# Three 32-byte gaps between tiles in SBUF, in a fused attention and feed-forward kernel

## What was changed

Three tiles of one column each become the columns of one tile, and three unused tiles of 8 float32 (32 bytes in each partition) are allocated: ahead of w1_hi, behind wo1_hi, and ahead of hidden_hi.

```diff
-        eps_col = sbuf("eps_col", [P, 1])
-        minus_half_eps = sbuf("minus_half_eps", [P, 1])
-        three_halves = sbuf("three_halves", [P, 1])
+        small = sbuf("small", [P, 3])
+        eps_col, minus_half_eps, three_halves = (small[:, i:i + 1] for i in range(3))
         tau_col = sbuf("tau_col", [P, 1])
         g_col = sbuf("g_col", [P, DC])
 
+        sbuf("gap_w1", [P, 8])
         w1_hi = sbuf("w1_hi", [P, DC, FF1], F32R)
         with ExitStack() as early:
             win_raw = sbuf("win_raw", [P, DC, FF1], F32, early)
         w1_lo = sbuf("w1_lo", [P, DC, FF1], F32R)
         wo1_hi = sbuf("wo1_hi", [P, F1, D], F32R)
+        sbuf("gap_wo1", [P, 8])
         wo1_lo = sbuf("wo1_lo", [P, F1, D], F32R)
...
         act_out = sbuf("act_out", [P, 2, TILE])
         hidden = sbuf("hidden", [P, 2, TILE])
+        sbuf("gap_hidden", [P, 8])
         hidden_hi = sbuf("hidden_hi", [P, SLOTS, TILE], F32R)
         hidden_lo = sbuf("hidden_lo", [P, SLOTS, TILE], F32R)
```

## The computation

```python
# channel attention: q, k, v are (6016, 256), normalised over the tokens
qn = q / (norm(q, axis=tokens) + 1e-6);  kn = k / (norm(k, axis=tokens) + 1e-6)
s = kn.T @ qn / tau                      # 256 x 256
a = softmax(s)
x = v @ a
# first feed-forward layer, d_ff = 2048
h = maximum(x @ w_in, 0)
x = (h * h) @ w_out
# second feed-forward layer, d_ff = 1536
xn = x / sqrt(mean(x * x) + 1e-6) * rms_g
y = (silu(xn @ w_gate) * (xn @ w_val)) @ w_out2
```

## The kernel as it stood

| quantity | value |
|---|---|
| time, median of 2 runs | 1224.16 us (1223.77 to 1224.56) |
| span of the profiled execution | 1222.6 us |
| PE busy | 1163.0 us, 95% |
| PEld busy (weight loads, overlap PE) | 968.1 us, 79% |
| DVE busy | 685.6 us, 56% |
| ACT busy | 548.1 us, 45% |
| POOL busy | 292.4 us, 24% |
| DMA | 46.36 MB, mean 38 GB/s |
| chain that ended last | PE 87%, DVE 7%, issue 2% |

### Profiler output for the unedited kernel

One profiled execution on the slowest core, in us unless ns is written; L12 is line 12 of the kernel. 1 busy time (PEld: TensorE's weight loads), 2 busy tenths in 40 slices (PEclk: granted clock), 3 DMA queues, 4 the chain that ended last, 5 costly groups with the idle time before them and its releaser, 6 DMA issues.

```text
span 1222.6 us, 14882 instructions
## 1 busy us (share of the span) xinstructions
PE 1163.0 (95%) x5186; PEld 968.1 (79%) x5186; DVE 685.6 (56%) x769; ACT 548.1 (45%) x824; POOL 292.4 (24%) x169
## 2 busy tenths in 40 slices
PE   5648899999999999999999999999999999999998
PEld 4436678888888888888898888888888888888888
DVE  7996878678667767767783433333333333333333
ACT  6635345555555555555554433333333333333332
POOL 6860843133233323413341200000000000000000
PEclk9978999999999999999999999999999999999999
DMA  6550310011011011000101011011010110100000
GB/s 197 181 215 27 88 42 23 13 36 34 0 34 34 0 34 34 6 29 31 35 1 35 14 52 35 1 35 34 0 34 1 34 34 0 34 30 0 18 18 14
DMA packets 18981, 46.36 MB, mean 38 GB/s; under 512 B 1664, under 2 KB 2688, under 8 KB 18560
## 3 DMA queue, kind: packets, MB, share of 16 engines
q1 hardware_dynamic: 18944, 45.88, 11.4%
HBM read 33.56 MB, written 12.32 MB: 38 GB/s over the span
## 4 chain that ended last, share of the span: by engine, by line
PE 87%; DVE 7%; issue 2%; DMA 1%; POOL 1%; ACT 1%; DVEq 0%; SPq 0%; ACTq 0%
PE bank L684 17%; PE bank L685 17%; PE bank L686 17%; PE y_psum L684 12%; PE y_psum L685 12%; PE y_psum L686 12%; DVE sq_sum L556 3%; DVE hidden_lo L625 1%; DVE hidden L622 1%; DMA piece_raw<-w_gate 1%; POOL wg_lo L353 1%; DVE win_hi L571 0%; DVE wg_hi L642 0%; DVE qk_split L551 0%; POOL piece_raw L351 0%
## 5 line engine op out<-in xcount | busy, mean ns | idle before, releaser
L625 DVE TENSOR_TENSOR hidden_lo<-hidden,hidden_hi 128x512 fp32r<-128x512 f32 (+1 forms) x336 | 267.7, 797 | 119.7 <-ACT hidden_hi L455 110.9
L684 PE MATMUL y_psum<-hidden_hi,wo_hi 128*128 128x512 f32 (+1 forms) x672 | 260.2, 387 | 8.7 <-DVE hidden_lo L625 8.6
L685 PE MATMUL y_psum<-hidden_lo,wo_hi 128*128 128x512 f32 (+1 forms) x672 | 259.0, 385 | 0.0
L686 PE MATMUL y_psum<-hidden_hi,wo_lo 128*128 128x512 f32 (+1 forms) x672 | 258.8, 385 | 0.0
L622 DVE TENSOR_TENSOR hidden<-act_out 128x512 f32<-128x512 f32 (+1 forms) x192 | 179.5, 935 | 126.3 <-ACT act_out L441 125.3
L622 DVE TENSOR_TENSOR hidden<-bank,act_out 128x512 f32<-128x512 f32 (+1 forms) x144 | 97.9, 680 | 264.0 <-PE bank L686 260.0
L441 ACT ACTIVATE act_out<-bank 128x512 f32<-128x512 f32 (+1 forms) x192 | 113.2, 590 | 229.6 <-PE bank L686 200.4
L455 ACT ACTIVATE hidden_hi<-hidden 128x512 fp32r<-128x512 f32 (+1 forms) x144 | 89.7, 623 | 224.8 <-DVE hidden L622 224.8
L320 POOL TENSOR_TENSOR x_lo<-x_raw,x_hi 128x1024 fp32r<-128x1024 f32 (+1 forms) x24 | 56.3, 2345 | 526.7 <-ACT x_hi L415 526.7
L684 PEld LDWEIGHTS y_psum<-hidden_hi,wo_hi 128*128 128x128 f32 x672 | 126.2, 188 | 37.5 <-DVE hidden_lo L625 13.7
L452 ACT ACTIVATE act_out<-bank 128x512 f32<-128x512 f32 (+1 forms) x144 | 84.9, 589 | 147.8 <-PE bank L686 147.7
(11 more groups left out here) (103 smaller groups left out, 1365.5 us busy)
## 6 DMA issues: line engine op xcount, KB each, us to landing
qk_raw<-q SPq DMA_DIRECT2D x11, 512.0 KB, 3.8
qk_raw<-k SPq DMA_DIRECT2D x11, 512.0 KB, 4.6
x_raw<-vT SPq DMA_DIRECT2D x11, 512.0 KB, 4.3
normalised_x<-y SPq DMA_DIRECT2D x11, 512.0 KB, 3.1
x_raw<-normalised_x SPq DMA_DIRECT2D x11, 512.0 KB, 4.3
outT<-y SPq DMA_DIRECT2D x11, 512.0 KB, 3.1
win_raw<-w_in SPq DMA_DIRECT2D x1, 2048.0 KB, 9.3
qk_raw<-w_out SPq DMA_DIRECT2D x1, 2048.0 KB, 8.5
```

Source lines behind the costliest of these rows:

```text
L625: dve.tensor_tensor(hidden_lo[:, f % SLOTS, 0:w], hidden[:, f % 2, 0:w], f32(hidden_hi[:, f % SLOTS, 0:w]), ALU.subtract).then_inc(hidden_ ...
L684: pe.matmul(out, left[0], right[0], start=start, stop=False)
L685: pe.matmul(out, left[0], right[1], start=False, stop=False)
L686: return pe.matmul(out, left[1], right[0], start=False, stop=stop)
```

## Timing with the edit

Run time went up by 2.0%.

The changed kernel takes 1249.64 us (median of 2 runs, 1249.05 to 1250.23) against 1224.16 us: the ratio is 1.0203, 95% interval 1.0186 to 1.022. It is 25 us slower, far more than the runs of one kernel differ; whether that is more than 2% the interval leaves open. The forecast was no change, 1,223 us with a range up to 1,228.

A forecast was written before the change was run, and what follows sets the result against it. TensorE was taken to bound the kernel, by the distance between matmul starts times 4,896 feed-forward matmuls. With no instruction, wait or byte changed and no price for the moved addresses, the sum was zero: 1,223 us, range 1,203 to 1,228.

The forecast's parts named there:

- What bounds the kernel: Where the tiles move, TensorE sets the end: distance between matmul starts times 4,896 feed-forward matmuls; VectorE and ScalarE under 70% busy.
- a stationary operand's remainder shows no price, and the sum is zero: Feed-forward weights: ones_r at remainder 0 loads in 188 ns like wo_hi at 32, so moved addresses change nothing: 1,223 us.
- The slower side: Feed-forward matmuls: weight load and stream conflict, 3 ns x 4,896 = 15 us more; slower by over 2% had chance 0.05.
- The faster side: Moving hidden_hi and hidden_lo to remainder 0 saves 28 us (1,195 us), 69 with weights too; over 2% faster, chance 0.12.
- the 14 ns above 512 columns at 2.4 GHz: Feed-forward matmuls: 227 ns from start to start against 213 ns for 512 columns, some 14 ns over.

## Looking back

### Why the prediction was wrong

The forecast was no change, 1,223 us, and the kernel takes 1249.64 us instead of 1224.16. The main cause: most of the rows that TensorE streams no longer lie at a multiple of 256 bytes from the weights that they meet. In step, at such a multiple, float32r matmuls of 512 columns start 226.7 ns apart; at a distance of 32 bytes they start 233 to 234 ns apart. In the changed kernel x begins 32 bytes past w1 and 32 bytes ahead of wg and wv, modulo 256, hidden 64 bytes past wo1_hi and 32 past wo1_lo, and only hidden and wo2 are still in step. There the average is 232.1 ns in the first layer and 232.3 ns in the second, 5.4 and 5.8 ns more than before. For the 2,112 and 2,376 matmuls of 512 columns that would be 11.4 and 13.8 us; the layers lost 10.5 and 14.1 us, all but 1.2 us of the difference of the two spans.

- **What bounds the kernel: right.** TensorE is busy without a gap at the full clock in the long stretches of both kernels, and the loss is the rate of its matmuls times their number. In 400 us of the second layer it starts 1,766 matmuls before and 1,722 after, 226.5 and 232.3 ns each.
- **The step that failed: "a stationary operand's remainder shows no price, and the sum is zero".** It put the price of the moved addresses at nothing, and it looked at each operand's own remainder of 64 bytes. That remainder does not count: with all tiles moved by 32 bytes together the kernel took 1224.66 us. A single gap of 64 bytes ahead of hidden, which leaves every remainder of 64 alone, took 1244.79 us, and gaps of 256 or 512 bytes in its place took 1224.92 and 1224.72 us. What counts is the distance between the streamed row and the weights, modulo 256 bytes, and the change took most pairs from 0 to 32 or 64 bytes. In a kernel of nothing but weight loads and matmuls the rate went from 226.7 ns at distance 0 to 229.2 ns at 64 and 233 to 234 ns at the other multiples of 32, and came back at 256.
- **The evidence for that step was the wrong row.** It took the recorded durations, 188 ns for the weight load of ones_r and of the others, 392 ns for their matmuls. The load takes 188 ns in step and out of step, and the matmul's record, which overlaps the next one, moved by 4 ns (387 to 391 ns for hidden_hi with wo_hi), so neither gives the loss. The ones_r matmuls moreover come in twos, too few to show a rate of their own. Differences of starts do, and the trace of the kernel before held a stretch that is out of step already, the product that makes w1 out of win, which is streamed, and attnT, the weights there. Its timeline:

```profile
104.39 0.40 PE L684 MATMUL bank<-win_hi,attnT_hi 128*128 128x512 f32 x1
...
109.76 0.40 PE L686 MATMUL bank<-win_hi,attnT_lo 128*128 128x512 f32 x1
```

  These are 23 steps in 5.37 us, 233.5 ns each, against 227 ns in the layers. The stream lies 96 bytes past the weights there, modulo 256 (the three small tiles ahead of attnT take 96 bytes, k_norm and k_rnorm 64), and the kernel of nothing but loads and matmuls has 233.8 ns for that distance.
- **The slower side was seen and sized too small.** The forecast worked out "3 ns x 4,896 = 15 us" for a conflict between load and stream, which would have been 1,238 us, yet its range ended at 1,228; a loss of over 2%, or 24 us, it gave one chance in twenty. The out-of-step layout costs 5.4 to 5.8 ns on the average of a layer. The 3 ns came from no row, so naming this side was a guess at the kind of the effect and not a reading of it.
- **The faster side does not exist here.** It was held possible that part of the 14 ns above 512 columns at 2.4 GHz is paid for an operand that begins in the middle of 64 bytes. It is not: with weights, x and hidden all at remainder 0 the kernel took 1224.66 us, as before. Nothing tried at 512 columns of float32r, multiples of 4 bytes below 32 and of 32 bytes up to 992, gave less than about 227 ns in a steady group.
- **Why it is not a sum over the tiles.** With the gap ahead of hidden alone the kernel took 1248.64 us, with the other two alone 1235.35 us, together 1249.64. In the second layer hidden and wo2 are in step even after the change, but the twelve matmuls over x ahead of them are not, and the six over hidden are just about what it takes to settle. With hidden alone moved by 32 bytes and all weights kept in step with x (1242.97 us), the first six matmuls over x after those over hidden took 232 ns each though in step, and the next six 227. So interleaving tiles in step with tiles out of step earns little: in the changed kernel the six take 1162.09 - 1160.71 = 1.38 us, 230 ns each:

```profile
1160.71 0.39 PE L686 MATMUL y_psum<-hidden_hi,wo_hi 128*128 128x512 f32 x1
...
1162.09 0.40 PE L686 MATMUL bank<-x_hi,wg_hi 128*128 128x512 f32 x1
```

- **How far this is shown.** That the distance of stream and weights sets the rate is shown by the kernel of nothing but loads and matmuls, in which nothing else varies, and the full kernel follows it: with only the second layer's weights moved by 32 bytes, which puts its 2,376 matmuls of 512 columns out of step, 1,239 us were forecast from those rates and 1239.65 measured. Whether the weights that count are the matmul's own or those loaded while it streams is not shown, and no run here was made to separate the two. Nor is shown what happens within the chip. A collision of the two reads is the obvious picture, and the price of 32 bytes did shrink with a shorter load, from 7 ns with 128 columns of weights to 0.8 ns with 32; but it shrank because the matmuls at distance 0 slowed from 226.7 to 231.7 ns, which that picture does not explain. Nor is it shown why 12 bytes or 28 bytes of distance do less harm than 20.

The layouts with every stream in step with its weights (the kernel before, all at remainder 0, gaps of 256 or 512 bytes) are equal within 0.1%, and none beats the kernel before.

### What to carry to other kernels

Where float32r matmuls of 512 columns run back to back, put streamed tiles and weights at the same remainder of 256 bytes, all of them, and check it after every small tile that is added ahead of them: each rounds up to 32 bytes and can shift everything behind it. The price here was 5.4 to 5.8 ns of 227 ns a matmul, 2% of the kernel. Read a matmul's rate from the differences of its starts, or from the count in a stretch that is busy throughout, not from the recorded duration of the load, which did not change, nor from that of the matmul, which overlaps the next. Before a change of layout is called neutral, look in the trace for a stretch that already has the new relation.

### What the runs showed of the hardware

- Period 256 bytes: 226.7 ns at distance 0, 229.2 at 64, 233 to 234 at 32, 96, 128, 160, 192 and 224; 4 bytes give 237 ns, 12 bytes 229, 20 bytes 240 and 28 bytes 227. This is for 128 columns of weights and 512 streamed. The clock was 1.00 in these groups, and no other engine was at work.
- Rates repeat exactly (5.61 us for 24 matmuls at 32, 288, 544 and 800 bytes). After a change of distance they take about five matmuls to settle (232 ns for the first six, 227 for the next six). Moving both addresses by 32 bytes at an unchanged distance costs some settling too: 24 such matmuls average 228 ns.
- The effect depends on the type and the widths. Float32r with 384 columns took 173.3 to 173.8 ns at distances 0, 32 and 64 and 175.4 ns at 128. With 96, 64 and 32 columns of weights and 512 streamed, 32 bytes cost 3.7, 1.7 and 0.8 ns, while the rate at distance 0 rose to 229.6, 230.0 and 231.7 ns. Bfloat16 with 512 columns took 215.8 ns at every distance, in steps of 32 bytes up to 224. The Trainium skill, page "TensorE: Matmul & The Clock Gate", section "Wait — 56ns, not 53.3ns?", gives the columns divided by 2.4 GHz and about 2.5 ns on top, 215.7 ns for 512. By that, the bfloat16 rows here agree (215.8), and the float32r rows, 226.7 ns at best, do not.
- The Trainium skill, page "SBUF — State Buffer", section "Operand start alignment", says that its alignment rule "is about legality, not speed". By that, the rows here agree: every address used here is a multiple of the 4 bytes of an element, and the times differ by up to 13 ns a matmul.
